# Start, zero-state products and warming matmuls of a chunked gated recurrence ahead of two feed-forward stages

### What is the reference?

```python
def _attn_ref(q, k, v, i_gate, f_gate, o_gate):        # 2 x 8 heads, 768 steps, head_dim 40
    for t in range(S):
        m_new = np.maximum(f_gate[:, :, t] + m, i_gate[:, :, t])
        f_stab = np.exp(f_gate[:, :, t] + m - m_new)
        i_stab = np.exp(i_gate[:, :, t] - m_new)
        m = m_new
        C = f_stab[:, :, None, None] * C + i_stab[:, :, None, None] * np.einsum('bhd,bhe->bhde', vt, kt)
        n = f_stab[:, :, None] * n + i_stab[:, :, None] * kt
        h_tilde = np.einsum('bhde,bhe->bhd', C, qt)
        denom = np.maximum(np.abs(np.einsum('bhd,bhd->bh', n, qt)[:, :, None]), 1.0)
        y[:, :, t] = 1.0 / (1.0 + np.exp(-o_gate[:, :, t])) * h_tilde / denom

def _moe_ref(x, w_in, w_out):                          # 1536 x 320, d_ff 2048
    h = x @ w_in
    sp = np.where(h > 20.0, h, np.log1p(np.exp(np.minimum(h, 20.0))))
    return (h * np.tanh(sp)) @ w_out

def _moe2_ref(x, w_gate, w_output_gate, w1, w2):       # 8 experts, 320 -> 1024 -> 320, top 1
    e_idx = np.argmax(x @ w_gate, axis=1)
    for e in range(E):
        mask = e_idx == e
        ye = np.maximum(x[mask] @ w1[e], 0.0) @ w2[e]
        out[mask] = gate_w[mask, None] * eom[mask, e, None] * ye
```

### What was edited?

- `i_gate` is loaded through the scalar engine's queue as its first transfer, instead of second on the sync engine's.
- `mrow` is loaded by the sync engine between the loads of tile 0 and the first weight piece, instead of by the scalar engine between two sigmoids. Its memset comes first on VectorE.
- `keep_warm` is called at four places of the prologue, with 2, 5, 6 and 4 matmuls.
- In the loop the calls of `keep_warm` are for three matmuls per tile instead of five: none before the exponents (`weights`), one before the scores.
- Tiles 0 and 6, where a batch begins and the state is zero, have no product with the state; tile 5, the last of batch 0, no longer updates it. Counts of semaphores follow (`updates`, `carried`, `k_loads`).

```diff
--- before.py
+++ after.py
@@ -70,8 +70,9 @@
 MISH_PIECES = 2 * NKC + len(W_OUT_PIECES)
 
 
-WARM = (1, 2, 1, 0, 1)
+WARM = (0, 1, 1, 0, 1)
 HELP_2 = 3
+START_WARM = (2, 5, 6, 4)
 WARM_EXPERTS = (6, 4)
 
 def build_program(nc, qT, kT, k_tok, v_tok, i_gate, f_gate, o_gate, w_in, w_out, w_gates, w1, w2, out):
@@ -269,6 +270,21 @@
 
             return bass.ds(tile * P, P)
 
+        def gate_rows(g):
+            return g.rearrange("h (t i) -> t h i", i=P)
+
+        def updates(t):
+
+            return sum(s % CHUNKS != CHUNKS - 1 for s in range(t + 1))
+
+        def carried(t):
+
+            return sum(s % CHUNKS != 0 for s in range(t + 1))
+
+        def k_loads(t):
+
+            return sum(s % CHUNKS != CHUNKS - 1 for s in range(t % 2, t + 1, 2))
+
         def heads(t):
             return t[:].rearrange("p (h n) -> p h n", h=HEADS)
 
@@ -303,27 +319,22 @@
 
         @block.sync
         def _(sp):
-            def gate_rows(g):
-                return g.rearrange("h (t i) -> t h i", i=P)
-
             sp.dma_start(f96[:], gate_rows(f_gate)).then_inc(gates_in, 16)
-            sp.dma_start(i96[:], gate_rows(i_gate)).then_inc(gates_in, 16)
-
             def load_tile(t):
                 p = t % 2
                 if t >= 2:
                     sp.wait_ge(s_made, 2 * t - 2)
                 for j in range(2):
                     sp.dma_start(kT_sb[p][HIGH * j:HIGH * j + HD, :], kT[t, j]).then_inc(kT_in[p], 16)
-                if t >= 2:
-                    sp.wait_ge(inter_made, t - 1)
-                else:
+                if t < 2:
                     sp.wait_ge(zeroed, 2)
+                elif carried(t - 2) > 0:
+                    sp.wait_ge(inter_made, carried(t - 2))
                 for j in range(2):
                     sp.dma_start(qT_sb[p][HIGH * j:HIGH * j + HD, :], qT[t, j]).then_inc(qT_in[p], 16)
-                if t + 1 < TILES:
+                if t % CHUNKS != CHUNKS - 1:
                     if t >= 2:
-                        sp.wait_ge(kw_done, 2 * t - 2)
+                        sp.wait_ge(kw_done, 2 * updates(t - 2))
                     sp.dma_start(ktok_sb[p][:], k_tok[t]).then_inc(ktok_in[p], 16)
                 if t >= 2:
                     sp.wait_ge(intra_made, t - 1)
@@ -360,6 +371,11 @@
                                w_out.rearrange("(c p) n -> p c n", p=P)[:, c0:c0 + cn, :])
 
             load_tile(0)
+            sp.wait_ge(prep, 1)
+            for j in range(2):
+                sp.wait_ge(mhl_ready, j + 1)
+                sp.dma_start(mrow[LOW * j:LOW * j + TILES, :].bitcast(F32).rearrange("t (h i) -> t h i", h=HEADS),
+                             mhl[:, j, :].bitcast(F32)).then_inc(mrow_in, 16)
             mish_piece(0)
             load_tile(1)
             mish_piece(1)
@@ -441,10 +457,10 @@
             def weigh_k(t):
 
                 p = t % 2
-                pool.wait_ge(ktok_in[p], 16 * (t // 2 + 1))
+                pool.wait_ge(ktok_in[p], 16 * k_loads(t))
                 pool.wait_ge(exp_done, 2 * t + 2)
                 if t >= 2:
-                    pool.wait_ge(kv_made, t - 1)
+                    pool.wait_ge(kv_made, updates(t - 2))
                 elif t == 0:
                     pool.wait_ge(kw_zeroed, 2)
                 for j in range(2):
@@ -458,7 +474,7 @@
                 if t > 0:
                     pool.wait_ge(xtile_done, t)
                 mish_split(t)
-                if t + 1 < TILES - 1:
+                if (t + 1) % CHUNKS != CHUNKS - 1 and t + 1 < TILES:
                     weigh_k(t + 1)
 
             def expert_piece(e, j):
@@ -533,17 +549,12 @@
 
         @block.scalar
         def _(act):
+            act.dma_start(i96[:], gate_rows(i_gate)).then_inc(gates_in, 16)
             for c in range(3):
                 act.dma_start(sig_o[:, 4 * c:4 * c + 4, :], o_gate[:, 4 * c:4 * c + 4, :]).then_inc(ogate_in[c], 16)
             for c in range(3):
                 act.wait_ge(ogate_in[c], 16)
                 act.activation(sig_o[:, 4 * c:4 * c + 4, :], sig_o[:, 4 * c:4 * c + 4, :], ACT.Sigmoid).then_inc(sig_ready, 1)
-                if c == 1:
-                    act.wait_ge(mhl_ready, 2)
-                    act.wait_ge(prep, PREPS)
-                    for j in range(2):
-                        act.dma_start(mrow[LOW * j:LOW * j + TILES, :].bitcast(F32).rearrange("t (h i) -> t h i", h=HEADS),
-                                      mhl[:, j, :].bitcast(F32)).then_inc(mrow_in, 16)
             act.preload_act_table_set("natural_log_exp_and_others")
             act.wait_ge(m_ready, 1)
             act.wait_ge(col_copied, 1)
@@ -558,7 +569,7 @@
                     if q == 0:
                         if t >= 2:
                             act.wait_ge(prob_done, 2 * t - 2)
-                            act.wait_ge(kw_done, 2 * t - 2)
+                            act.wait_ge(kw_done, 2 * updates(t - 2))
                         else:
                             act.wait_ge(gT_ready, 1)
                     head = 2 * (q % PAIRS) + q // PAIRS
@@ -724,12 +735,12 @@
         def _(dve):
             is0 = lambda v: isinstance(v, int) and v == 0
 
+            dve.memset(mrow[:].bitcast(F32), 0.0).then_inc(prep, 1)
             for p in range(2):
                 dve.memset(qT_sb[p][:], 0.0).then_inc(zeroed, 1)
             ends_in = scan_in[:].rearrange("o j (s c) -> o j s c", c=CHUNKS)
             dve.memset(ones96[:], 1.0).then_inc(scan_prep, 1)
             dve.memset(ends_in[:, :, :, 0:1], NEG).then_inc(scan_prep, 1)
-            dve.memset(mrow[:].bitcast(F32), 0.0).then_inc(prep, 1)
             dve.memset(state[:], 0.0).then_inc(prep, 1)
             dve.memset(a_all[:], 0.0).then_inc(prep, 1)
             dve.memset(ones8[:], 1.0).then_inc(prep, 1)
@@ -796,17 +807,18 @@
                 return ps[0:rows, bank, 0:HEADS * V1].rearrange("p (h n) -> p h n", h=HEADS)
 
             def scale_inter(t):
-                dve.wait_ge(inter_made, t + 1)
+                dve.wait_ge(inter_made, carried(t))
                 dve.tensor_tensor(heads(y_sb), bank_heads(INTER_PS, P), per_head(r_tok, t, P, V1), ALU.mult).then_inc(inter_scaled, 1)
 
             def carry(t):
 
-                dve.wait_ge(inter_made, t + 1)
+                if carried(t) > 0:
+                    dve.wait_ge(inter_made, carried(t))
                 pairs = state[:].rearrange("p (h n) -> p h n", h=PAIRS)
                 a_pair = a_all[:, bass.ds(t * PAIRS, PAIRS)].unsqueeze(2).to_broadcast([PR, PAIRS, 2 * V1])
                 dve.tensor_tensor(pairs, pairs, a_pair, ALU.mult).then_inc(decayed, 1)
-                dve.wait_ge(decayed, t + 1)
-                dve.wait_ge(kv_made, t + 1)
+                dve.wait_ge(decayed, updates(t))
+                dve.wait_ge(kv_made, updates(t))
                 for j in range(2):
                     rows = slice(HIGH * j, HIGH * j + HD)
                     own = state[rows, :].rearrange("p (h j n) -> p h j n", j=2, n=V1)[:, :, j, :]
@@ -816,8 +828,11 @@
             def outputs(t):
 
                 dve.wait_ge(intra_made, t + 1)
-                dve.wait_ge(inter_scaled, t + 1)
-                dve.tensor_tensor(heads(y_sb), heads(y_sb), bank_heads(INTRA_PS, P), ALU.add).then_inc(y_summed, 1)
+                if t % CHUNKS == 0:
+                    dve.tensor_copy(heads(y_sb), bank_heads(INTRA_PS, P)).then_inc(y_summed, 1)
+                else:
+                    dve.wait_ge(inter_scaled, carried(t))
+                    dve.tensor_tensor(heads(y_sb), heads(y_sb), bank_heads(INTRA_PS, P), ALU.add).then_inc(y_summed, 1)
                 dve.wait_ge(y_summed, t + 1)
                 nq = heads(y_sb)[:, :, HD]
                 dve.scalar_tensor_tensor(out=rden[:], in0=nq, scalar=-1.0, in1=nq, op0=ALU.mult,
@@ -848,10 +863,11 @@
 
             for t in range(TILES):
                 probs(t, t % 2)
-                scale_inter(t)
+                if t % CHUNKS != 0:
+                    scale_inter(t)
                 if t > 0:
                     turn_lo(t - 1)
-                if t + 1 < TILES:
+                if t % CHUNKS != CHUNKS - 1:
                     carry(t)
                 outputs(t)
 
@@ -1100,9 +1116,9 @@
 
             def from_state(t, p):
 
-                if not is0(t):
-                    pe.wait_ge(inter_scaled, t)
-                    pe.wait_ge(state_done, 2 * t)
+                if carried(t) > 1:
+                    pe.wait_ge(inter_scaled, carried(t) - 1)
+                pe.wait_ge(state_done, 2 * updates(t - 1))
                 keep_warm(INTER_PS, WARM[4])
                 for j in range(PAIRS):
                     mm = pe.matmul(ps[:, INTER_PS, 2 * j * V1:2 * (j + 1) * V1], hcols(qT_sb[p], j, P),
@@ -1111,10 +1127,9 @@
 
             def to_state(t, p):
 
-                pe.wait_ge(kw_done, 2 * t + 2)
-                pe.wait_ge(v_in[p], 16 * (t // 2 + 1))
+                pe.wait_ge(kw_done, 2 * updates(t))
                 if not is0(t):
```

(18 more changed lines are left out.)

### What does the profiler show before the change?

One profiled execution on the slowest core, in us unless ns is written; L12 is line 12 of the kernel. 1 busy time (PEld: TensorE's weight loads), 2 busy tenths in 40 slices (PEclk: granted clock), 3 DMA queues, 4 the chain that ended last, 5 costly groups with the idle time before them and its releaser, 6 DMA issues.

```text
span 533.7 us, 9906 instructions
## 1 busy us (share of the span) xinstructions
PE 468.6 (88%) x2960; PEld 421.4 (79%) x2961; DVE 295.5 (55%) x674; ACT 229.5 (43%) x502; POOL 227.9 (43%) x238
## 2 busy tenths in 40 slices
PE   2699999996999999999999966039999999999993
PEld 1278777886999899899989955016999989898993
DVE  4136667677899766766776783413433334434331
ACT  2515434526787666756666643112222222222220
POOL 2223443422222211121121163773888888988601
PEclk9999999998999999999999987559999999999999
DMA  8333655493222000000000012573445544442200
GB/s 280 73 90 113 160 165 134 142 258 104 56 61 80 2 0 2 0 0 0 0 0 0 0 45 69 188 209 110 138 127 151 149 146 139 151 140 95 91 21 1
DMA packets 39866, 49.26 MB, mean 92 GB/s; under 512 B 16028, under 2 KB 32928, under 8 KB 39840
## 3 DMA queue, kind: packets, MB, share of 16 engines
q1 hardware_dynamic: 34968, 39.80, 26.7%
q10 hardware_dynamic: 3384, 5.20, 3.3%
q0 software_dynamic: 1488, 3.95, 2.0%
HBM read 41.75 MB, written 8.22 MB: 94 GB/s over the span
## 4 chain that ended last, share of the span: by engine, by line
PE 80%; DMA 5%; DVE 5%; POOL 3%; issue 3%; SPq 2%; ACT 1%; ACTq 0%; DVEq 0%; POOLq 0%
PE ps L1184 17%; PE ps L1186 16%; PE ps L1185 16%; PE ps L1131 4%; PE ps L1338 3%; PE ps L1070 3%; POOL scattered L502 2%; PE ps L1080 2%; PE ps L1096 2%; PE ps L1108 2%; PE ps L1198 2%; PE ps L1138 2%; PE ps L1200 2%; PE ps L1311 2%; PE ps L1313 2%
## 5 line engine op out<-in xcount | busy, mean ns | idle before, releaser
L425 POOL TENSOR_TENSOR wts<-stage,wts 128x1024 fp32r<-128x1024 f32 (+3 forms) x48 | 106.0, 2208 | 36.8 <-DVE xtile L836 33.8
L471 POOL TENSOR_SCALAR u_buf<-u_buf 128x384 f32<-128x384 f32 x64 | 35.1, 548 | 148.2 <-ACT u_buf L606 148.0
L1184 PE MATMUL ps<-wts,g_hi 128*128 128x320 f32 x192 | 61.1, 318 | 12.8 <-DVE g_lo L884 9.6
L867 DVE SCALAR_TENSOR_TENSOR n_buf<-u_buf 128x384 f32<-128x384 f32 x64 | 35.6, 557 | 46.0 <-POOL u_buf L471 46.0
L1186 PE MATMUL ps<-wts,g_lo 128*128 128x320 f32 x192 | 60.7, 316 | 0.0
L1185 PE MATMUL ps<-wts,g_hi 128*128 128x320 f32 x192 | 60.2, 314 | 0.0
L606 ACT ACTIVATE u_buf<-ps 128x384 f32<-128x384 f32 x64 | 31.4, 491 | 55.2 <-PE ps L1200 55.2
L1070 PE MATMUL ps<-mask_neg,ident_b 128*128 128x512 bf16 x69 | 27.5, 451 | 28.7 <-DMA scattered<-x,pos 24.4
L1184 PE MATMUL ps<-wts,hT 128*128 x152 | 48.5, 319 | 1.7 <-DVE hT L1032 1.7
L1184 PEld LDWEIGHTS ps<-wts,g_hi 128*128 128x128 f32 x192 | 37.2, 194 | 14.6 <-DVE g_lo L884 10.6
L699 ACT ACTIVATE hT<-ps 128x512 fp32r<-128x512 f32 x38 | 20.7, 598 | 63.3 <-PE ps L1338 63.3
(11 more groups left out here) (203 smaller groups left out, 1142.6 us busy)
## 6 DMA issues: line engine op xcount, KB each, us to landing
stage<-w SPq DMA_DIRECT2D x16, 512.0 KB
stage<-w SPq DMA_DIRECT2D x16, 480.0 KB
stage<-w SPq DMA_DIRECT2D x16, 256.0 KB
scattered<-pad_rows SPq DMA_DIRECT2D x19, 161.0 KB, 4.0
xs<-scattered ACTq DMA_DIRECT2D x19, 161.0 KB, 2.3
stage<-w SPq DMA_DIRECT2D x8, 320.0 KB
stage<-w_out SPq DMA_DIRECT2D x5, 480.0 KB
stage<-w_in SPq DMA_DIRECT2D x4, 512.0 KB
```

The lines of the kernel that those rows point to most:

```text
L425: pool.tensor_tensor(lo[:], src[0:rows], hi[0:rows].bitcast(F32), ALU.subtract).then_inc(piece_lo, 1)
L471: pool.tensor_scalar(u_buf[b][:], u_buf[b][:], E20, 0.0, ALU.min, ALU.max).then_inc(c_done, 1)
L867: dve.scalar_tensor_tensor(out=n_buf[b][:], in0=u_buf[b][:], scalar=2.0, in1=u_buf[b][:], op0=ALU.add, op1=ALU.mult).then_inc(n_done, 1)
L1184: pe.matmul(out, lhs[0], rhs[0], start=first, stop=False)
```

### What were the times without the change?

| | |
|---|---|
| median of three executions | 567.56 us |
| lowest, highest | 542.67, 586.51 us |
| profiled execution | 535.44 us |
| its span | 533.7 us |
| TensorE (PE) busy | 468.6 us (88%) |
| VectorE (DVE) busy | 295.5 us (55%) |
| ScalarE (ACT) busy | 229.5 us (43%) |
| GpSimd (POOL) busy | 227.9 us (43%) |

### Did it help?

Run time went down by 4.2%.

The changed kernel takes 515.03 us (median of ten executions, 512.87 to 519.82); the kernel before takes 555.41 us (ten executions, 535.08 to 586.51). The ratio is 0.9576, with a 95% interval of 0.9503 to 0.9649; it is nearer to one than the medians' own ratio (0.927) because it leaves out the longer executions of the kernel before. The profiled execution took 513.45 us with a span of 511.7 us, 22.0 us less than the span before.

The account below looks back on a forecast made before the run. TensorE was taken to set the pace. About 9 us gained up to tile 1 plus nearly 7 us in the loop made 16 us, giving 551 us, lowered to 545 for fewer long low-clock executions; range 519 to 567.

Parts of the forecast that it names:

- Gates earlier: Ahead of the loop: with i_gate on a second queue, the scans should begin some 4 us earlier.
- First weights near 12 us: Prologue: mrow, issued ahead of the weight pieces and tile 1, should land near 12 us instead of 18.7.
- Rise near 31 us, 9 us gained up to tile 1: TensorE's clock rises some 12 us earlier; work up to tile 1's state update ends near 34 us instead of 42.67.
- Ten of the matmuls priced at 0.43 us each on the path: Prologue: of 17 new matmuls at the low clock, seven fall into waits and ten cost 4.3 us.
- Loop, nearly 7 us: Loop over tiles: two fewer warming matmuls save 4.8 us; tile 6's product and tile 5's update go too.
- Only 6 us for a narrower spread: Whole kernel: fewer executions with a long low-clock stretch, so the forecast is put at 545 us, below 551.
- The base: Whole kernel: the 16 us gain was taken from the median of the kernel before, giving 551 us.
- The rival, that fewer warming matmuls keep the clock low in the loop: Loop: clock stays low or falls; five low-clock tiles cost about 5.5 us each, some 579 us; slower given 0.12.

### Why was the prediction wrong?

It forecast 545 us with a range of 519 to 567; the kernel took 515.03. The direction was right, and so was the kind of cause, an earlier end of the low-clock stretch; but the step that moved this end failed, and so did the price of the spread. The main cause of the measured outcome is the moment at which TensorE's clock rises from 1.2 to 2.4 GHz. In the kernel before it rose in the middle of the loop over tiles, at a place that differed between executions: at about 43 us in the profiled one of 535.44 us, and at 141 us in another of 582.06 us, whose loop ended 44.9 us later and whose rest took the same time to 1.4 us. In the changed kernel it rises by 15.7 us, ahead of the first tile, and the executions lie within 7 us.

- **Gates earlier: right.** The scans were to begin some 4 us earlier; they begin 4.9 us earlier (3.75 us, not 8.66).
- **First weights near 12 us: missed by 3.7 us.** They begin at 15.70 us. Two transfers took longer than the step allowed: tile 0's queries needed 7.36 us, so that the first scores wait for them until 10.93 us, and `mrow` was issued by 8.2 us but, with the prologue's warming matmuls taken out, landed only at 14.74 us, after 6.50 us. The DMA engines had a mean busy share of 1.0 from 5 to 10 us. Which of the other transfers held these two up was not separated. The last 0.9 us, by comparison with that run, are warming matmuls that were counted as falling into a wait.
- **Rise near 31 us, 9 us gained up to tile 1: the costliest step in the profiled pair.** The rise came at 15.7 us and the gain was 13.8 us (tile 1's update at 28.84 us, not 42.67). The step took the low-clock stretch from TensorE's first steady work to the rise (24 us before, 21 in the forecast) as nearly fixed, and moved its end ahead by 12 us, although by its own numbers TensorE starts only 9 us earlier; the seventeen matmuls of the prologue entered as a cost alone. With all seventeen taken out of the changed kernel the rise came at about 34.5 us, not far from the forecast: the other 19 us are theirs. With only the five ahead of the first weights kept it came at about 48 us in the profiled execution. So the stretch isn't fixed.
- **Ten of the matmuls priced at 0.43 us each on the path: too dear.** All ten run at the high clock, 0.22 us each, since the rise comes before them.
- **Loop, nearly 7 us: 8.1 us measured.** The two warming matmuls were priced at 0.32 and 0.22 us, but a tile became 0.72 us shorter (6.80, not 7.52): the first product of the weights, which followed one of them, went from 0.42 to 0.23 us as well. Eight periods of 0.72 us, tile 6's product and tile 5's update (2.0 us), and 0.3 us of an update at the low clock make up the 8.1 us. That the weight transfers shift along with the loop was right: behind it both kernels take 428.0 us.
- **Only 6 us for a narrower spread: the costliest step at the median.** The medians differ by 40.4 us, the profiled pair by 22.0, and the forecast had 22.6 in all. Most of the other 18 us are, as far as the one long execution traced shows, executions of the kernel before that stayed at the low clock for more tiles, at 13.95 us each instead of 7.52. The prediction saw the spread of 44 us and a possible low-clock stretch, but it didn't work out that seven tiles at 6.4 us make 45 us, about the spread. The unit price in its rival, 5.5 us a tile, was near.
- **The base.** The forecast started from 567.56 us, the median of three executions; over ten it is 555.41. Measured from the base that it used, the gain is 52.5 us and not 40.4, beside the 22.6 forecast.
- **The rival, that fewer warming matmuls keep the clock low in the loop: it didn't come.** The kernel before with three a tile instead of five and nothing else took 538.24 us beside 568.36, 30 us less. In the changed kernel five a tile again took 522.28 us, 7 us more.

The parts of the change don't add up. Beside a kernel before that took 568.36 us at the median, the prologue's warming matmuls alone gave 529.08 us, with executions 2.7 us apart, and everything but them 525.56 us, with executions 17 us apart. In the traced executions each brings the rise forward (31.8 and 34.5 us), and it can be brought forward only once. What the warming matmuls have to themselves is that the executions agree; what takes the kernel from 529 to 515 us is the rest of the change: the earlier prologue, the shorter tiles and the dropped products. Why the loop with three warming matmuls a tile gives a shorter median than the one with five, by more than their own time, is open: with six it took 556.90 us (551.37 to 564.31), beside a kernel before of 561.67 (537.37 to 582.88), so the number alone doesn't order them.

The Trainium skill ("TensorE: Matmul & The Clock Gate", "What's actually happening") says that the low clock is the default which activity releases, and that the moment of the transition moves by some 500 ns with where the first matmul falls. That the low clock comes first agrees with these traces; that activity releases it agrees only in part, as in one execution TensorE was busy without a gap for some 118 us before the rise. The 500 ns don't hold for this kernel: two executions of the same program rose 98 us apart, and here the measurement decides.

### What carries over to other kernels?

Where executions of one kernel lie far apart, compare the durations of one matmul shape at several moments before anything else: a stretch at twice the usual duration tells the low clock, even where TensorE is busy all the time and the granted clock is shown as full. Don't leave it to a loop like this one to raise the clock (43 us in one execution, 141 us in another). Seventeen warming matmuls spread from the first wait up to the first tile brought the rise ahead of the loop's first `inside` and the executions within 7 us; the five at the first weights alone left it in the loop in the execution traced. Check in several executions that the rise always comes there. Once the clock is high before the loop, warming matmuls inside a loop that TensorE paces cost their full time and somewhat more (0.72 us a tile for two priced at 0.54).

### What did the runs show of the hardware?

TensorE stayed at 1.2 GHz from the start to 141 us in one execution of the kernel before, although it was busy without a gap from about 23 us on (14.00 of 14.00 us from 60 to 74 us, a tile in 13.95 us). A tile there holds sixteen products of 41 columns in 3.34 us, eight of 82 columns in 1.63 us and eight more in 1.35 us, beside 512-column ones of 0.43 us. Another execution of the same program rose at 43 us. That a TensorE without idle time can miss the rise for a hundred microseconds was not expected, and why it did is not shown. Nor was it expected that the granted clock in the profile reads 1.00 in all that time: in every trace here it reads 1.00 from the start to the first fall behind the loop, whatever the durations say.
